# Row normalization on VectorE, a plainer P·V product and an earlier last transpose in thresholded attention with two MLPs

### What is the reference?

```
scores = scale * np.matmul(q, k.transpose(0, 1, 3, 2))
thresh = np.max(scores, axis=-1, keepdims=True) - tau
scores = np.where(scores >= thresh, scores, -1000000000.0)
attn = np.exp(scores - np.max(scores, axis=-1, keepdims=True))
attn = attn / (np.sum(attn, axis=-1, keepdims=True) + 1e-09)
x = np.matmul(attn, v)                   # heads side by side: 2304 x 512
h = x @ w_in;  x = (h * (1.0 / (1.0 + np.exp(-1.702 * h)))) @ w_out
h = x @ w_in2; out = (h * np.tanh(log1p(exp(h)))) @ w_out2
```

### Which lines change?

The normalization `e * inv_sum + even_share` of steps 16 and later goes from ScalarE to VectorE, behind the reciprocal. The two-sided P·V takes its fifth key tile as one matmul of all 128 rows and full width on the first side, in place of two matmuls of 64 rows and half width, one on each side. In slots with a two-sided P·V group, the fifth transpose (behind the wait for the sum) comes straight behind the scores, ahead of all MLP halves. Idle matmuls at the start go from 9 to 6, and from 6 to 3 in slot 0.

```diff
@@ pe_pv
-            sides = (slice(0, D), slice(D, P))
-            for j in range(NJ - 1):
-                pe.matmul(bank[sides[j % 2], 0:w], v[:, j, :], moving[:, j, :], start=j < 2, stop=False)
-            for side in range(2):
-                c = slice(side * w // 2, (side + 1) * w // 2)
-                mm = pe.matmul(bank[sides[side], c], v[0:D, NJ - 1, :], moving[0:D, NJ - 1, c], start=False, stop=True)
+            sides = 1 if g < H else 2
+            for j in range(NJ):
+                rows = slice((j % sides) * D, (j % sides + 1) * D)
+                mm = pe.matmul(pv_bank(g)[rows, 0:w], v_raw[u % 2][:, j, :], pv_moving(g)[:, j, :],
+                               start=j < sides, stop=j >= NJ - sides)
             mm.then_inc(s["pv_done"], 1)
...
-        def act_norm(act, n):
+        def dve_norm(dve, n):
             e = e_buf[n % 3][:, 0:S]
...
-            act.activation(e, e, ACT.Identity, bias=even_share[:, n % 4:n % 4 + 1],
-                           scale=inv_sum[:, n % 4:n % 4 + 1]).then_inc(s["normed"], 1)
+            dve.tensor_scalar(e, e, inv_sum[:, n % 4:n % 4 + 1], even_share[:, n % 4:n % 4 + 1], ALU.mult,
+                              ALU.add).then_inc(s["normed"], 1)
@@ block.tensor
-            pe_idle(pe, 9)
+            pe_idle(pe, 6)
...
-                        pe_idle(pe, 6 if n == 0 else 3)
+                        pe_idle(pe, 3)
...
                 if n + 1 < N:
                     pe_scores(pe, n + 1)
-                early = len(halves) // 2
-                for piece, part in halves[:early]:
-                    pe_half(pe, piece, part)
                 if n - 2 < N:
                     wait_sums(pe, g + 1)
                     pe_turn(pe, n - 2, range(NJ - 1, NJ))
-                for piece, part in halves[early:]:
+                for piece, part in halves:
                     pe_half(pe, piece, part)
@@ block.scalar: both calls of act_norm(act, n - 1) are removed
@@ block.vector
                     dve_inv(dve, n - 1)
+                    if n - 1 >= FRONT:
+                        dve_norm(dve, n - 1)
```

More of the change, by code:

```diff
@@ L515, in act_exp @@
                            bias=neg_max[:, n % 4:n % 4 + 1], scale=-1.0).then_inc(s["exped"], 1)
-        def act_norm(act, n):
+        def dve_norm(dve, n):
             e = e_buf[n % 3][:, 0:S]
-            act.wait_ge(s["inverted"], n + 1)
-            act.wait_ge(s["share_ready"], n + 1)
-            act.activation(e, e, ACT.Identity, bias=even_share[:, n % 4:n % 4 + 1],
-                           scale=inv_sum[:, n % 4:n % 4 + 1]).then_inc(s["normed"], 1)
+            dve.wait_ge(s["inverted"], n + 1)
+            dve.wait_ge(s["share_ready"], n + 1)
+            dve.tensor_scalar(e, e, inv_sum[:, n % 4:n % 4 + 1], even_share[:, n % 4:n % 4 + 1], ALU.mult,
+                              ALU.add).then_inc(s["normed"], 1)
         def act_p_hi(act, n):
@@ L938, in _ @@
                 if n < FRONT + 3:
-                    if n - 1 >= FRONT:
-                        act_norm(act, n - 1)
                     if n >= 0:
@@ L960, in _ @@
                         act_pv(act, GROUP_AT[n - 3])
-                    if n - 1 < N:
-                        act_norm(act, n - 1)
                     if not turn_first and n - 2 < N:
```

### What does the profiler show before the change?

The page is one execution under the profiler, slowest core; times in us unless marked ns, Lnnn a source line. Parts: engine busy times, 40 slices in busy tenths (PEclk is TensorE's granted clock), DMA queues, the critical chain, the costliest instruction groups (busy, mean ns, idle before and its releaser), DMA issues.

```text
span 1141.5 us, 19451 instructions
## 1 busy us (share of the span) xinstructions
PE 1117.1 (98%) x7638; PEld 998.0 (87%) x7638; DVE 664.3 (58%) x1231; ACT 706.2 (62%) x939; POOL 262.3 (23%) x446
## 2 busy tenths in 40 slices
PE   9899999999999999999999999999999999999998
PEld 6577778889888989898988999999989989998997
DVE  4776777677677666776675334665443345344333
ACT  4688887677678767776775222585554564455453
POOL 3566753333334333333341000000000000000000
PEclk9999999999999999999999999999999999999999
DMA  2544433222232231332220104410000000000000
GB/s 63 160 146 141 132 113 93 65 84 77 83 100 88 63 111 54 101 92 77 80 82 22 41 20 161 144 57 28 28 28 1 28 28 29 29 28 28 1 28 28
DMA packets 60155, 78.73 MB, mean 69 GB/s; under 512 B 6560, under 2 KB 45984, under 8 KB 60064
## 3 DMA queue, kind: packets, MB, share of 16 engines
q1 hardware_dynamic: 60064, 77.49, 22.2%
HBM read 63.83 MB, written 13.63 MB: 68 GB/s over the span
## 4 chain that ended last, share of the span: by engine, by line
PE 90%; DVE 4%; ACT 4%; issue 2%; POOL 0%; ACTq 0%; POOLq 0%; DVEq 0%
PE ps_s L727 18%; PE ps_r L612 16%; PE ps_r L632 14%; PE ps_r L750 9%; PE ps_t L481 7%; PE ps_s L463 6%; PE ps_t L504 5%; PE ps_t L750 5%; PE ps_t L632 4%; PE ps_t L507 2%; PE ps_r L497 2%; PE ps_s L452 1%; PE ps_t L612 1%; ACT e_buf L514 1%; DVE x_lo L783 1%
## 5 line engine op out<-in xcount | busy, mean ns | idle before, releaser
L550 DVE SCALAR_TENSOR_TENSOR e_buf<-ps_s,neg_thr,e_buf 128x576 f32<-128x576 f32 x144 | 117.7, 817 | 114.9 <-ACT e_buf L514 109.2
L612 PE MATMUL ps_r<-x_hi,wi_lo 128*128 128x256 f32 x544 | 157.7, 290 | 0.1
L612 PE MATMUL ps_r<-x_hi,wi_hi 128*128 128x256 f32 x544 | 153.6, 282 | 0.0
L612 PE MATMUL ps_r<-x_lo,wi_hi 128*128 128x256 f32 x544 | 153.6, 282 | 0.0
L794 DVE COPY hidden<-ps_s 128x768 f32<-128x768 f32 x48 | 45.9, 957 | 170.5 <-PE ps_s L727 170.5
L526 ACT COPY pt<-ps_t 128x640 f32<-128x640 f32 x144 | 99.9, 694 | 71.0 <-PE ps_t L481 70.3
L823 ACT ACTIVATE m_lo_raw<-m_lo_raw 128x1536 f32<-128x1536 f32 x24 | 35.8, 1493 | 168.6 <-DVE m_lo_raw L801 168.6
L578 POOL TENSOR_SCALAR neg_thr<-neg_max,tau_sb 128x1 f32<-128x1 f32 x144 | 72.0, 500 | 276.1 <-DVE neg_max L543 276.1
L632 PE MATMUL ps_r<-g_hi,wo_lo 128*128 128x256 f32 x464 | 135.4, 292 | 0.0
L727 PE MATMUL ps_s<-x_hi,wi_lo 128*128 128x384 f32 x384 | 129.0, 336 | 2.4 <-DVE x_lo L783 2.4
L632 PE MATMUL ps_r<-g_hi,wo_hi 128*128 128x256 f32 x464 | 130.9, 282 | 0.0
(11 more groups left out here) (100 smaller groups left out, 2694.0 us busy)
## 6 DMA issues: line engine op xcount, KB each, us to landing
k_ll_raw<-in_k SPq DMA_DIRECT2D x56, 288.0 KB, 2.8
v_raw<-in_v SPq DMA_DIRECT2D x64, 160.0 KB, 2.2
wi_lo_raw<-in_moe_w_in SPq DMA_DIRECT2D x16, 512.0 KB, 3.7
wo_lo_raw<-in_moe_w_out SPq DMA_DIRECT2D x16, 512.0 KB, 4.0
q_raw<-in_q SPq DMA_DIRECT2D x32, 192.0 KB, 3.0
x_scratch<-y_acc SPq DMA_DIRECT2D x9, 512.0 KB, 3.3
x_lo_raw<-x_scratch SPq DMA_DIRECT2D x6, 768.0 KB, 4.8
out_rows<-rows_out SPq DMA_DIRECT2D x18, 256.0 KB, 2.1
```

What stands on the lines that cost most here:

```text
L550: dve.scalar_tensor_tensor(out=e, in0=scores(n), scalar=neg_thr[:, c], in1=e, op0=ALU.is_le, op1=ALU.mult, accum_out=row_sum[:, c]).then_i ...
L612: mm = pe.matmul(bank[:, part * CH:(part + 1) * CH], wi[w][:, k, f * P:(f + 1) * P], x[:, k, :], start=t == 0, stop=t == 3 * KT - 1)
```

### How long did it take before?

| | |
|---|---|
| median of 3 runs | 1151.02 us (1143.29 to 1151.13) |
| the profiled execution's own time | 1143.29 us |
| its span | 1141.5 us |
| PE busy | 1117.1 us (98%) |
| DVE busy | 664.3 us (58%) |
| ACT busy | 706.2 us (62%) |
| POOL busy | 262.3 us (23%) |
| DVE busy, 300 to 450 us | 105.55 of 150 us |
| ACT busy, 300 to 450 us | 108.03 of 150 us |
| PE share of the chain that ended last | 90% |

### What happened to the run time?

The edit cost 1.1% of the run time.

The changed kernel takes 1161.07 us (median of 9 runs, 1157.38 to 1162.75), the kernel before 1146.79 us in the same comparison (9 runs, 1143.29 to 1151.17). The ratio is 1.0109, 95% interval 1.0085 to 1.0135: slower by 1.1%, about 12.5 us (it compares the means; the medians lie 14.3 us apart).

A forecast was written before the change was run, and what follows sets the result against it. TensorE was taken to bound the kernel where the change acts. Terms of +4, +14, -5 and -1 us made +12 on 1151, hence 1163; 1161 us was given as likeliest, with a range of 1144 to 1180.

The forecast's parts named there:

- the product: P·V on TensorE: three one-sided matmuls of 320 columns in a row, some 0.07 us more in each of 56 groups, +4 us.
- the wait for the sum: TensorE after the scores, waiting for VectorE's sum: 0.25 us on average in 56 groups, +14 us.
- the relief of ScalarE: ScalarE loses 128 instructions of 874 ns, transposed tiles come earlier; fewer TensorE waits, mainly before 150 us: -5 us.
- the start: Fewer idle matmuls at the start of the kernel, about -1 us.
- bare stand: With no MLP half between scores and sum, TensorE stands for at least 0.15 us.
- late sum: VectorE normalizes ahead of gate and sum, about 0.4 us, delaying the sum in slots where VectorE comes late.

### Why was the prediction right in its number and wrong in its reasons?

The prediction was 1161 us, and the chip gave 1161.07, ratio 1.0109 to the kernel before, about +12.5 us. Its terms were +4 us for the product, +14 for the wait for the sum, -5 for the relief of ScalarE and -1 for the start, +12 in all. That the last digits agree is luck twice over. The base was 1151 us, the median of three runs, and nine runs gave 1146.79: the 10 us added to it were too few by 2.5 (4.3 by the medians). And the terms for the wait and for the relief do not stand, with errors that cancelled in part.

**The main cause is the normalization on VectorE, put ahead of the row maximum, where it collides with GpSimd's weight split.** Counted between the starts of the same exp instruction in two traces, the changed kernel loses 7.5 us on the kernel before from step 6 to step 40, and 5.2 from there to step 143. With the whole normalization back on ScalarE, and the new product, the early transpose and the fewer idle matmuls kept, the kernel took 1148.34 us, ratio 1.0008 (0.9985 to 1.0032). With it back on ScalarE only in steps 16 to 41, where GpSimd splits the weights, 1149.04 us, and steps 6 to 40 went 8.4 us faster than in the changed kernel; up to 1.7 us of that is a drop of the clock that only the changed kernel has there. Undisturbed the instruction takes 0.58 us; nine times in that stretch it took 1.32 us or more beside a GpSimd instruction of about 1.3 us, ten if the one at 165.91 us is counted. The 22 of that stretch took 20.1 us in all, 7.3 more than at 0.58 us each, about the size of the loss. Without the split, and with TensorE taking the high part of the weights for the low part that was left out, the same kernel lost nothing in that stretch (-0.3 us for +7.5), and took 1152.13 us. With the normalization still on VectorE but behind the maximum, while ScalarE does exp, it lost nothing there either (-0.1 us), and took 1149.40 us.

The Trainium skill, SBUF — State Buffer, section "SBUF: two separate sides", says that VectorE and GpSimd share a pair of ports, which certain VectorE instructions and any GpSimd one take for the whole instruction while the other is blocked. The trace agrees: 0.58 us alone, 1.35 us beside the split, 0.59 on the mean (0.76 at most) once the split was gone. Seven of the ten end 0.31 us after the GpSimd instruction beside them (151.94 and 151.63 us, for one).

**Why that reaches TensorE.** VectorE and ScalarE form a serial loop in each step: mask, reciprocal, MLP work, sum, maximum, exp, next mask. On ScalarE the normalization ran beside this loop; on VectorE it is in it. In the changed kernel the chain between 99.54 and 104.20 us is exactly this loop, 4.66 us from mask to mask with 1.35 of normalization. The sum comes late, TensorE stood 2.06 us for it until 153 us, and its granted clock then fell to 0.52 for a window of 2 us and 0.63 for the next, another 1.7 us. That the stand caused the drop is argued from its place only: the kernel before with the new product alone has a drop of the same size at 117 us, with no wait over 1.02 us in the 4 us ahead of it. In the whole kernel TensorE's waits for the sum rose from 1.8 us to 12.5. After the split has ended the normalization's bare 0.58 us costs much less: steps 40 to 143 lose 5.2 us, and 2.0 of these are left with it on ScalarE, so about 3.2.

**The wait for the sum, +14 us: wrong in its reason.** It was made of a bare stand of at least 0.15 us in 56 groups (8 us; its own rows, 310.6 to 310.72, give 0.12) and of a late sum (0.10 us more on average, 6 us). With the early transpose alone, where TensorE has no MLP work ahead of the wait, the kernel took 1144.08 us, ratio 0.9991 (0.997 to 1.0011): the bare stand costs nothing in sum. It does exist (waits for the sum up by 3.1 us), but the tile goes to ScalarE sooner, and the waits ahead of the scores shrink by 3.7 us. The failed step was to add the stand in each of 56 groups and to credit nothing for what comes earlier. The profile of that kernel shows 9 waits for the sum, not 56. The late sum was foreseen in kind, and mis-sized: 0.4 us for the instruction (0.58 measured), and the collision that makes it 1.35 wasn't thought of. The normalization costs 8.4 + 3.2 = 11.6 us in the two stretches, and the ratios with it on VectorE and on ScalarE (1.0109 and 1.0008) are 11.6 us apart too. This, and not the stand, fills the +14.

**Relief of ScalarE, -5 us: wrong.** It was expected in the first 150 us, and that is where the change lost most. In the 105 us from 60 us on ScalarE was busy 88.4 us before the change and 67.2 after it, and it then waited 19.0 us for the maximum (0.4 before): the freed time went into waiting for VectorE. Where the normalization does no harm, behind the maximum, the relief is whole, and still the kernel is no faster than with the normalization on ScalarE (1149.40 and 1148.34 us). Idle time on the average was no measure of what ScalarE could take on either: 12 copies of about 1 us put on it made steps 6 to 40 9.3 us longer than in the kernel before, with the normalization on either engine.

**The product, +4 us: right, a little small.** Alone it made the kernel 1150.02 us, ratio 1.0047 (1.0024 to 1.0069), +5.4 us; the traces give 1.76 us for 1.64 at 320 columns and 1.44 for 1.38 at 256, which is 5.3 us in 56 products. The last tile now runs on one side only, where it had been two half-width matmuls, one on each side. The estimate from three matmuls in a row on one side was 0.07 us for each product, and the rows give 0.09.

**The start, -1 us: nothing that can be told from zero.** Alone, fewer idle matmuls gave 1148.05 us, ratio 0.9986 (0.9962 to 1.0011).

**What the parts leave open.** Product and early transpose give +5.4 and -1.0 us alone and +0.9 together, with the fewer idle matmuls (ratio 1.0008), each known to about 2.6 us. Whether they help each other can't be said from these runs. Nor can an exact share of the collision in the 7.8 us that went with the split. Taking the split away also frees GpSimd for its small instructions that the mask waits for (5.0 us of such waits in 60 to 165 us of the kernel before, 0.3 in the changed one), and 1.7 of the 7.8 us are the drop of the clock, which may or may not belong to the collision. The kernel before without the split would be the missing control.

### What carries over to other kernels?

When work moves from one engine to another that is idle enough on average, look at the place it gets in the receiver's order: inside a loop of two engines it can cost its full time in each step that this loop bounds, behind the instruction that hands over to the other engine it may cost none (1149.40 us for 1161.07). Look too at what runs beside it on GpSimd before you take its duration from an undisturbed row. Before two traces are compared in total, compare them at the same instruction at several points and look at the granted clock in between; here a different start had put 5.4 us into the difference of the spans, and a drop of the clock 1.7 us.

### What was not expected of the hardware?

- Executions start in different ways, also those of kernels with the same instructions there. In some, TensorE's matmuls take twice their time until about 20 us (2.29 for 1.21 us for the same four records), though TensorE is busy nearly without a pause from 1.5 us on; that makes 5.4 us. The recorded granted clock reads 1.00 throughout (window 0 to 25 us of the kernel with the normalization on ScalarE, columns as above):

```profile
0.00:25.00 25.00, 23.49 (x80) 16.99 (x81) 10.28 (x29) 8.51 (x13) 7.45 (x21) 1.00 0.17 47
```

  At the start the durations are the witness, not that column. The Trainium skill, TensorE: Matmul & The Clock Gate, section "What's actually happening", has the matmuls of the start at half the clock and the length of that phase different from run to run. The trace agrees in the doubled durations and in that the length of the phase differs between executions.
- A stand of 2.06 us of TensorE, amid work that had kept it nearly full, was followed by a granted clock of 0.52 and 0.63 in two windows of 2 us. A stand's length did not decide it: one of 1.94 us for the same instruction (the first transposes after 60 us) was followed by 1.00 in the changed kernel and by 0.60 and 0.55 in the kernel with the normalization behind the maximum, and with the new product alone waits of 0.68 and 1.02 us were enough for 0.62 and 0.53.
- A VectorE instruction of 0.58 us took up to 1.66 us beside one of GpSimd. The records show it as busy for all of that time, not as waiting: only its duration gives it away.
